# Attention scores of ten head pairs as split fp32r products, one head after the other

### Which function is being tuned?

```python
# q, k, v: (4, 8, 576, 64) fp32; block-causal attention in blocks of 64
scores = scale * np.matmul(q, k.transpose(0, 1, 3, 2))
scores = np.where(block_i >= block_j, scores, -1000000000.0)
attn = softmax(scores);  attn_out = np.matmul(attn, v)
x = attn_out.transpose(0, 2, 1, 3).reshape(2304, 512)
# _moe_ref: w_in (512, 2048), w_out (2048, 512)
h = x @ w_in;  g = np.maximum(0.01 * h, h);  x2 = g @ w_out
# _moe2_ref: 8 experts, top 1, tokens with x2 @ w_skip <= 0 pass through
out = x2 + gate * (relu(x2 @ w1[e]) @ w2[e])
```

### Which lines change?

The first six pairs keep the old form. From the seventh pair on, each head is loaded by itself, k and q twice each, into both halves of the partitions. ScalarE writes q_hi, the scaled q rounded to fp32r; VectorE rounds k into k_st and writes the rest of q into q2; GpSimd overwrites the lower half of k_st with the rest of k; a DMA copies the rounded k into k2. The scores of a unit are then two fp32r products: q_hi (in both halves) against the high and low parts of k, and the low part of q against the high part of k, with four more rows that carry the mask. The units of a pair run through the first head, the unit of the last rows, and the second head, and each has a bank (the last rows two) of the ring of four. Its scores are issued first in the step, two steps ahead of its transposes. The products with v of a pair are two runs, steps 1 and 4 of the next pair, in place of three.

```diff
+ROW_PAIRS = 6
+ROW_UNITS = ROW_PAIRS * UNITS
+FIRST_SPLIT = 2 * ROW_PAIRS
...
-P_V = {7: (0, 0, 0, 2), 3: (1, 1, 0, 2), 5: (1, 1, 2, 5)}
-
-PT_ACT = (7, 8)
+P_V_ROWS = {7: (0, 0, 0, 2), 3: (1, 1, 0, 2), 5: (1, 1, 2, 5)}
+P_V_SPLIT = {1: (1, 0, 0, 2), 4: (1, 1, 0, 5)}
+O_ROWS = {8: (0, 0), 6: (1, 1)}
+O_SPLIT = {2: (1, 0), 5: (1, 1)}
...
-def head_tile(i):
-
-    return (i % 2, i // 2) if i < TAIL else ((i - TAIL - 1) % 2, 2 + (i - TAIL - 1) // 2)
-
-
-def group_of(u):
+def head_tile(u):
+
     p, i = divmod(u, UNITS)
-    return GROUPS * p + sum(last < i for last in GROUP_LAST)
+    if p < ROW_PAIRS:
+        return (i % 2, i // 2) if i < TAIL else ((i - TAIL - 1) % 2, 2 + (i - TAIL - 1) // 2)
+    return (0, i) if i < TAIL else (1, i - TAIL - 1)
+
+
+def by_act(p):
+
+    return (7, 8) if p < ROW_PAIRS else (3, 8)
+
+
+def p_v_at(s):
+
+    p, i = divmod(s, UNITS)
+    for table, rows in ((P_V_ROWS, True), (P_V_SPLIT, False)):
+        if i in table:
+            back, half, first, end = table[i]
+            if 0 <= p - back < N_PAIRS and (p - back < ROW_PAIRS) == rows:
+                return p - back, half, first, end
+    return None
+
+
...
+        q_raw = [sb(f"q_raw{i}", [P, QW], F32, r2) for i in range(2)]
+        k_raw = [sb(f"k_raw{i}", [P, S], F32, r2) for i in range(2)]
+        q_hi = [sb(f"q_hi{i}", [P, QW], F32R, r2) for i in range(2)]
+        q2_both = sb("q2", [P, 2, QW], F32R, r2)
+        k_st = [sb(f"k_st{i}", [P, S], F32R, r2) for i in range(2)]
+        k2_both = sb("k2", [P, 2, S], F32R, r2)
+        q2 = [q2_both[:, i, :] for i in range(2)]
+        k2 = [k2_both[:, i, :] for i in range(2)]
...
+        def s_slot(u):
+            p, i = divmod(u, UNITS)
+            return 10 * p + i + (i > TAIL)
+
+        def s_freed(u):
+
+            last = s_slot(u) + (u % UNITS == TAIL) - S_RING
+            if last < 0:
+                return 0
+            p, c = divmod(last, 10)
+            return UNITS * p + c + 1 - (c > TAIL)
+
         def score_out(u):
-            i = u % UNITS
-            c = 2 * BANK * (group_of(u) % 2)
-            if i == TAIL:
+            c = BANK * (s_slot(u) % S_RING)
+            if u % UNITS == TAIL:
                 return ps_s[:, c:c + 2 * BANK].rearrange("p (b c) -> p b c", b=2)[:, :, 0:S // 2]
-            h, qt = head_tile(i)
-            return ps_s[:, c + BANK * h:c + BANK * h + P * (qt + 1)]
+            return ps_s[:, c:c + P * (head_tile(u)[1] + 1)]
 
...
+        def load_head(e, n):
+
+            p, odd = divmod(n, 2)
+            b, h = p // KC, 2 * (p % KC) + odd
+            if n >= FIRST_SPLIT + 2:
+                e.wait_ge(s_qlo, n - FIRST_SPLIT - 1)
+                e.wait_ge(s_klo, n - FIRST_SPLIT - 1)
+            for half in (0, D):
+                e.dma_start(k_raw[odd][half:half + D, :], k_t[b, h, :, :]).then_inc(s_head[odd], 16)
+            cut = S - D
+            to = QW - D if odd else cut
+            for half in (0, D):
+                if odd:
+                    e.dma_start(q_raw[odd][half:half + D, 0:cut], q_t[b, h, :, 0:cut]).then_inc(s_head[odd], 16)
+                    e.dma_start(q_raw[odd][half:half + D, to:QW], q_t[b, h, :, cut:S]).then_inc(s_head[odd], 16)
+                else:
+                    e.dma_start(q_raw[odd][half:half + D, 0:S], q_t[b, h, :, :]).then_inc(s_head[odd], 16)
 
...
+            def copy_k(n):
+                e.wait_ge(s_khi, n - FIRST_SPLIT + 1)
+                e.dma_start(k2[n % 2][0:D, :].bitcast(F32), k_st[n % 2][0:D, :].bitcast(F32)).then_inc(s_k2[n % 2], 16)
...
+                    if s == 2:
+                        e.wait_ge(s_mask, 6)
+                        for both, mask in ((q2_both, row_q), (k2_both, row_k)):
+                            e.dma_start(both[D:D + 4, :, 0:DM].bitcast(F32),
+                                        mask.rearrange("p (o c) -> p o c", o=1).to_broadcast([4, 2, DM])).then_inc(s_maskd, 16)
+                    if i == 2 and ROW_PAIRS <= p + 1 < N_PAIRS:
+                        load_head(e, 2 * p + 3)
+                    if i == 3 and ROW_PAIRS <= p + 1 < N_PAIRS:
+                        copy_k(2 * p + 2)
...
+                    if i == 6 and ROW_PAIRS <= p + 2 < N_PAIRS:
+                        load_head(e, 2 * p + 4)
...
+                    if i == 7 and ROW_PAIRS <= p + 1 < N_PAIRS:
+                        copy_k(2 * p + 3)
...
+            e.memset(row_q, 1.0).then_inc(s_mask, 1)
+            e.memset(row_k, MASKED).then_inc(s_mask, 1)
+            e.wait_ge(s_mask, 2)
+            e.affine_select(out=row_q, in_=row_q, compare_op=ALU.is_ge, fill=0.0, base=0,
+                            pattern=[[1, DM]], channel_multiplier=-P).then_inc(s_mask, 1)
...
+            def low_k(n):
+                i, m = n % 2, n - FIRST_SPLIT
+                e.wait_ge(*before[0])
+                e.wait_ge(s_khi, m + 1)
+                e.tensor_tensor(k_st[i][D:P, :], k_raw[i][D:P, :], k_st[i][D:P, :].bitcast(F32),
+                                ALU.subtract).then_inc(s_klo, 1)
+                before[0] = s_klo, m + 1
...
+            def high_q(n):
+                odd, m = n % 2, n - FIRST_SPLIT
+                e.wait_ge(s_head[odd], (96 if odd else 64) * (m // 2 + 1))
+                if m < 2:
+                    e.wait_ge(s_gap, N_GAP)
+                else:
+                    e.wait_ge(s_score, UNITS * (n // 2 - 1) + (UNITS if odd else TAIL + 1))
+                e.activation(q_hi[odd][:, :], q_raw[odd][:, :], ACT.Copy, scale=D ** -0.5).then_inc(s_qhi, 1)
...
+                if ROW_PAIRS <= p + 1 < N_PAIRS:
+                    if i == 3:
+                        high_q(2 * p + 2)
+                    if i == 7:
+                        high_q(2 * p + 3)
...
+            def high_k(n):
+                odd, m = n % 2, n - FIRST_SPLIT
+                e.wait_ge(s_head[odd], (96 if odd else 64) * (m // 2 + 1))
+                if m >= 2:
+                    e.wait_ge(s_score, UNITS * (n // 2 - 1) + (UNITS if odd else TAIL + 1))
+                    e.wait_ge(s_k2[odd], 16 * (m // 2))
+                e.tensor_copy(k_st[odd][:, :], k_raw[odd][:, :]).then_inc(s_khi, 1)
+
+            def low_q(n):
+                odd, m = n % 2, n - FIRST_SPLIT
+                e.wait_ge(s_qhi, m + 1)
+                e.scalar_tensor_tensor(out=q2[odd][0:D, :], in0=q_raw[odd][0:D, :], scalar=D ** -0.5,
+                                       in1=q_hi[odd][0:D, :].bitcast(F32), op0=ALU.mult,
+                                       op1=ALU.subtract).then_inc(s_qlo, 1)
+
...
-                if i == 4 and p + 1 < N_PAIRS:
+                if i == 4 and p + 1 < ROW_PAIRS:
                     scale_q(p + 1)
+                if ROW_PAIRS <= p + 1 < N_PAIRS:
+                    if i == 3:
+                        high_k(2 * p + 2)
+                    if i == 5:
+                        low_q(2 * p + 2)
+                    if i == 7:
+                        high_k(2 * p + 3)
+                if i == 0 and ROW_PAIRS <= p < N_PAIRS:
+                    low_q(2 * p + 1)
                 if i == 0 and 1 <= p <= N_PAIRS:
                     invert(p - 1)
...
-            def scores(n):
+            def scores_of_both(n):
 
                 p, d = divmod(n, GROUPS)
+                u = UNITS * p + GROUP_LAST[d]
                 if d == 0:
                     e.wait_ge(s_q, p + 1)
                 if n == 0:
                     e.wait_ge(s_const, N_CONST)
-                if n >= 2:
-                    e.wait_ge(s_exp, UNITS * ((n - 2) // GROUPS) + GROUP_LAST[(n - 2) % GROUPS] + 1)
...
+            def scores(u):
+
+                p, i = divmod(u, UNITS)
+                if i in (0, TAIL):
+                    n = 2 * p + (i == TAIL)
+                    e.wait_ge(s_klo, n - FIRST_SPLIT + 1)
+                    e.wait_ge(s_k2[n % 2], 16 * ((n - FIRST_SPLIT) // 2 + 1))
+                    e.wait_ge(s_qlo, n - FIRST_SPLIT + 1)
+                if u == ROW_UNITS:
+                    e.wait_ge(s_maskd, 32)
+                    e.wait_ge(s_gap, N_GAP)
+                if s_freed(u):
+                    e.wait_ge(s_exp, s_freed(u))
+                c = BANK * (s_slot(u) % S_RING)
+                if i == TAIL:
+                    for h in range(2):
+                        for half in range(2):
+                            a, z = S // 2 * half, S // 2 * (half + 1)
+                            dst = ps_s[:, c + BANK * half:c + BANK * half + S // 2]
+                            e.matmul(dst, q_hi[h][:, DM:QW], k_st[h][:, a:z], start=h == 0, stop=False)
+                    for h in range(2):
+                        for half in range(2):
+                            a, z = S // 2 * half, S // 2 * (half + 1)
+                            dst = ps_s[:, c + BANK * half:c + BANK * half + S // 2]
+                            last = e.matmul(dst, q2[h][0:D + 4, DM:QW], k2[h][0:D + 4, a:z], start=False, stop=h == 1)
+                    last.then_inc(s_score, 1)
+                    return
```

(178 more changed lines are left out.)

### Where does the old version spend its time?

How to read it: one execution, slowest core, us unless ns; L and a number is a source line. 1 busy time by engine, 2 the same in 40 slices (tenths; PEclk the granted TensorE clock), 3 DMA queues, 4 the chain that set the end, 5 groups by cost and what they waited for, 6 DMA issues and landing times.

```text
span 792.6 us, 13416 instructions
## 1 busy us (share of the span) xinstructions
PE 773.8 (98%) x4818; PEld 627.7 (79%) x4818; DVE 351.4 (44%) x741; ACT 288.6 (36%) x691; POOL 114.8 (14%) x161
## 2 busy tenths in 40 slices
PE   7999999999999999999999999999999999999997
PEld 4556777788788777899987878778787879999996
DVE  5666443433233444013354565546554341444554
ACT  5566554432433444333432222222221131333533
POOL 0225442100100111200020000000000041222222
PEclk9999999999999999999999999999999999999999
DMA  3434564323333331275756556465562137777750
GB/s 123 122 102 143 156 173 129 100 84 88 110 90 87 105 91 56 84 197 157 195 168 207 152 173 194 150 187 154 167 195 69 31 94 241 237 233 239 235 171 4
DMA packets 90925, 112.78 MB, mean 142 GB/s; under 512 B 11338, under 2 KB 57690, under 8 KB 90864
## 3 DMA queue, kind: packets, MB, share of 16 engines
q1 hardware_dynamic: 88032, 107.62, 45.3%
q0 software_dynamic: 2080, 3.77, 1.5%
q10 hardware_dynamic: 752, 0.59, 0.3%
HBM read 83.46 MB, written 31.57 MB: 145 GB/s over the span
## 4 chain that ended last, share of the span: by engine, by line
PE 95%; issue 2%; ACT 1%; DVE 1%; DMA 0%; POOL 0%; DVEq 0%; POOLq 0%; ACTq 0%
PE ps_h L1315 11%; PE ps_hid L1526 10%; PE ps_x L1368 9%; PE ps_h L1317 9%; PE ps_h L1316 8%; PE ps_x L1370 8%; PE ps_x L1369 8%; PE ps_o L1298 6%; PE ps_s L1256 5%; PE ps_t L1272 4%; PE ps_y L1538 3%; PE ps_y L1539 3%; PE ps_y L1537 3%; PE ps_s L1249 2%; PE ps_tr L1381 1%
## 5 line engine op out<-in xcount | busy, mean ns | idle before, releaser
L1315 PE MATMUL ps_h<-xh,win_h 128*128 128x384 f32 x384 | 137.4, 358 | 2.4 <-ACT act L834 2.0
L1317 PE MATMUL ps_h<-xh,win_l 128*128 128x384 f32 x384 | 129.2, 336 | 0.0
L1316 PE MATMUL ps_h<-xl,win_h 128*128 128x384 f32 x384 | 129.0, 336 | 0.0
L1368 PE MATMUL ps_x<-wout_h,g_hi 128*128 128x512 f32 x288 | 117.0, 406 | 0.0
L963 DVE TENSOR_REDUCE neg_max<-ps_s 128x1 f32<-128x128 f32 (+2 forms) x144 | 72.7, 509 | 91.7 <-PE ps_s L1259 76.9
L834 ACT ACTIVATE act<-ps_h 128x384 f32<-128x384 f32 x96 | 47.2, 492 | 179.7 <-PE ps_h L1317 179.7
L1370 PE MATMUL ps_x<-wout_h,g_lo 128*128 128x512 f32 x288 | 112.5, 391 | 0.0
L1369 PE MATMUL ps_x<-wout_l,g_hi 128*128 128x512 f32 x288 | 112.2, 390 | 0.0
L822 ACT ACTIVATE prob<-ps_s,neg_max 128x128 f32<-128x128 f32 (+2 forms) x144 | 78.8, 550 | 41.1 <-DVE neg_max L963 40.4
L1315 PEld LDWEIGHTS ps_h<-xh,win_h 128*128 128x128 f32 x384 | 72.0, 187 | 23.9 <-issue 17.6
L1003 DVE TENSOR_TENSOR g_lo<-g_raw,g_hi 128x512 fp32r<-128x512 f32 x72 | 49.6, 689 | 77.4 <-ACT g_hi L844 77.3
(11 more groups left out here) (164 smaller groups left out, 941.5 us busy)
## 6 DMA issues: line engine op xcount, KB each, us to landing
w_sb<-in_w SPq DMA_DIRECT2D x64, 512.0 KB, 5.5
hidden<-act SPq DMA_DIRECT2D x96, 192.0 KB, 2.1
g_raw<-hidden SPq DMA_DIRECT2D x72, 256.0 KB, 4.2
q_sb<-in_q_t SPq DMA_DIRECT2D x16, 288.0 KB, 3.0
x2rows<-x SPq DMA_DIRECT2D x18, 256.0 KB, 2.5
out<-x SPq DMA_DIRECT2D x18, 256.0 KB, 2.8
k_sb<-in_k_t SPq DMA_DIRECT2D x15, 288.0 KB, 3.3
w_stage<-in_w_in SPq DMA_DIRECT2D x16, 256.0 KB, 2.9
```

What stands on the lines that cost most here:

```text
L1315: e.matmul(dst, win_h[:, f, kc, :], xh[slot][:, kc, :], start=kc == 0, stop=False)
L1316: e.matmul(dst, win_h[:, f, kc, :], xl[slot][:, kc, :], start=False, stop=False)
L1317: last = e.matmul(dst, win_l[:, f, kc, :], xh[slot][:, kc, :], start=False, stop=kc == KC - 1)
L1368: e.matmul(dst, hi, wout_h[:, f, :], start=f == 0, stop=False)
```

### How long did it take before?

| | before |
|---|---|
| median of 3 runs | 794.69 us |
| profiled execution | 794.33 us |
| span in its profile | 792.6 us |
| TensorE (PE) busy | 773.8 us, 98% |
| VectorE (DVE) busy | 351.4 us, 44% |
| ScalarE (ACT) busy | 288.6 us, 36% |
| GpSimd (POOL) busy | 114.8 us, 14% |
| chain that ended last | PE 95%, issue 2%, ACT 1%, DVE 1% |
| products with q and k (L1256, all pairs) | 52.5 us of PE |

### Faster or slower?

Run time went down by 0.99%.

The kernel takes 786.69 us after the change (median of 4 runs, 786.32 to 787.97) against 794.65 us before: 8.0 us less, a ratio of 0.9901 with a 95% interval of 0.9883 to 0.9918. The forecast was 785.0 us, within 781.0 to 790.0.

A forecast was written before the change was run, and what follows sets the result against it. TensorE was taken to bound the filled loop: scores save 1.0 us a pair, 10 us in ten, two runs with v some 0.1 us a pair more, less 1 to 2 us of waits, giving 785.0 us, range 781.0 to 790.0.

The forecast's parts named there:

- TensorE bounds the ten pairs: In the filled loop from about 80 us on, TensorE is always busy, so ten pairs gain what its work shrinks by.
- The cost of the scores: TensorE's score products per pair: old 4.1 us, 4.6 us with switching; new 3.3 us plus 0.3 us; 1.0 us saved.
- The 0.3 us added for the short products: New scores, per pair: products of 128 columns are too short to hide their weight load, 0.3 us more.
- the feared quarter rate: New scores: products of 128 and 256 columns might run at a quarter of the column rate; part of the slower case.
- The switch into half-height products: Ahead of each of the five old score groups of a pair, TensorE loses about 0.1 us to switching.
- Two runs with v instead of three: Products with v in two runs per pair instead of three save some 0.1 us a pair.
- The waits: New pieces on ScalarE, VectorE and DMA, and the copy of k, cost 1 to 2 us in new waits.
- All ten pairs gain alike: Each of the ten split pairs saves the same 1.0 us on scores, 10 us in ten.
- The way to 799 us: Slower case: quarter-rate short products, or rounding and copying k stalls TensorE 0.5 us and more per head; slower 0.06.

### Why was the prediction right, and where it was off?

The time was forecast as 785.0 us and is 786.7 us, 8.0 us less than before. The main cause of the gain is that TensorE, which bounds the filled loop, has 12.1 us less to do: it is busy for 761.7 us instead of 773.8. The forecast put that at 11 us. What it had too small is what comes back as waits: 5.7 us more standstill (24.5 against 18.8 us), where it allowed 1 to 2 us. That the time still came within 1.7 us is in part luck: more work went away than was forecast, and more waiting came, and the two errors pull against each other.

- **TensorE bounds the ten pairs: right.** With the scores issued later in the step and the copy of k issued from ScalarE's queue, TensorE's busy time stayed nearly the same (760.6 us against 761.7) and its standstill fell from 24.5 to 20.1 us; the kernel took 781.2 us instead of 786.7.
- **The cost of the scores: right in size.** 4.1 us a pair was the estimate for the old ones; the trace gives 0.45, 0.66, 0.87, 1.09 and 1.12 us, 4.2 us. 3.6 us was the estimate for the new; one head takes about 0.17, 0.23, 0.35 and 0.46 us and the last rows 1.05, so 2 x 1.21 + 1.05 = 3.5 us. The 0.3 us added for the short products measured about 0.1: two products of 128 columns take 0.17 us, where 0.45 ns a column gives 0.12. Two of 256 take 0.23 us, so the feared quarter rate did not come up.
- **What makes the scores cheaper: not told apart in the forecast.** Of the 0.7 us a pair between 4.2 and 3.5, the mask products are 0.5 (0.12 to 0.13 us in each of four groups), since four more rows of the split products now carry the mask. The products with q and k themselves shrink by 0.2 us. This is read from starts in the traces; no run took the mask product alone away.
- **The switch into half-height products: right in kind.** The forecast put it at 0.1 us for each of five groups. Four transposes ahead of a group hold TensorE 0.53 us, against 0.37 us where full-height products follow; of these 0.16 us some 0.07 come back at the first hidden product, which holds TensorE for 0.25 us instead of 0.18, so 0.1 us is left. With the old row-half scores moved ahead of the transposes they start 0.27 us behind a hidden product instead of 0.17. That move alone brought 3.0 us over all 16 pairs, 1.6 of them ahead of the first hidden product. Split scores pay no switch in front of the transposes (786.7 us) nor behind them, where the old ones stood (784.6 us): with the place of the old scores the whole gain is kept. So the form of the scores, and not their new place, is what shortens the work.
- **Two runs with v instead of three: right in kind, too small.** 0.1 us a pair was forecast; with three runs put back the kernel took 788.8 us, about 0.2 us a pair.
- **The waits: too small, and this is the term that missed.** They were to be 1 to 2 us because the other engines are half idle. So they were: none is busy for more than 12.3 of 20 us between 80 and 320 us. Yet TensorE stopped ahead of scores for 4.8 us, and these waits came from order. The copy of k stood behind eight transfers in SyncE's queue and was issued 4.9 us after k had been rounded; TensorE stopped for it for 1.2 and 0.75 us. With the copy on ScalarE's queue both stops went and the kernel took 785.2 us. The scores first in the step ask for an exponential earlier than before, 2.5 us in three stops; with the scores last in the step these went and it took 784.6 us. Both together took 781.2 us and left 0.2 us of these waits.
- **All ten pairs gain alike: wrong.** The sum multiplied one pair's gain by ten. The stretch with the first two split pairs takes 60.7 us after the change and 60.8 before, and the other eight bring 7.4 us. With the old form kept for two pairs more the kernel took 786.5 us, no more than after the change. In these two pairs TensorE stopped ahead of scores for 3.2 us (0.39, 0.75, 1.18 and 0.84 us), while w_in is still being loaded and split. With the scores later in the step and the copy on ScalarE's queue the same stretch takes 57.5 us, 3.2 us less, so these stops are what ate the gain.
- **The way to 799 us: its sum does not come out.** At a quarter of the rate the 1,536 columns of a pair's products of 128 and 256 columns would cost 3 x 0.45 ns each more, 2.1 us a pair; with two stalls of 0.5 us that is 31 us in ten pairs, an estimate of about 815 us.

The waits for ScalarE's copy of hidden products (2.4 us in 12 stops after the change, 2.0 us in 7 before) were taken away by no run, so what they cost stays open. The high and low parts, the full height and the order of the heads were only run together, so their shares are known from the traces alone.

### What carries over to other kernels?

When the engine that bounds the kernel gets less work, look at what it will then ask for sooner: an instruction moved ahead of its neighbours asks for its operands earlier, and that can cost what the work saved. Where a small transfer is waited for, put it on a queue with nothing ahead of it that waits itself. When a new form of a product is priced, price also what goes with the old one: here the mask product was worth more than the products with q and k. Two small waits can hide behind one another, so an edit that brings little alone is to be tried with its partner before it is dropped.

### What did the runs show of the hardware?

- Two fp32r products over 128 and 68 rows take, start to start, 0.35 us for 384 columns and 0.47 us for 512, where two fp32 products over 64 rows each, side by side in the row halves, take 0.75 and 0.96 us, and 0.87 and 1.09 us with their mask product. For both heads the split form costs 2 x 0.35 and 2 x 0.47 us with the mask in it, although it uses the array for one head at a time.
- A product over 68 rows keeps the pace of one over 128 rows: 384 columns start 0.17 to 0.18 us before the next instruction in either.
- Going from full-height products to row halves costs about 0.1 us, behind hidden products (0.27 us to the next start against 0.17) as behind four transposes (0.53 us against 0.37, of which 0.07 come back at the full-height product that follows). Four transposes ahead of products that use half of the columns also take 0.53 us. Going from fp32r hidden products to fp32r scores or to fp32 transposes costs nothing: 0.17 to 0.18 us to the next start.
- A 0.15 MB copy from SBUF to SBUF landed 4.2 us after its issue at a DMA share of 0.71; the transfers into that tile took 2.3 us at least, 2.8 us in the median and 4.2 us at most. Issued from ScalarE's queue they took 2.3, 2.8 and 5.4 us.
